# A routed second mixture whose first pass sums its rows from SBUF by one-hot matmuls, outside the loop, in place of a gather from DRAM

## The chip, the cores and the metric

The kernel runs on one core of a Trainium2 chip. The metric is the device time of one execution in microseconds; lower is better. Three executions of the kernel before took 1160.41 (the median), 1159.17 and 1161.32 us.

## The reference

Attention, then a mixture of experts with soft weights, then a mixture in which each token goes to two experts. Cut to what matters here:

```python
x = _attn_ref(q, k, v)          # 2 x 576 tokens of 512, 8 heads of 64, local and strided masks
x = _moe_ref(x, ...)            # 8 experts 512 -> 1024 -> 512, every token through every one
# _moe2_ref:
noisy_logits = x @ w_gate + np.log1p(np.exp(x @ w_noise)) * noise
top2 = np.argpartition(-noisy_logits, 2, axis=1)[:, :2]
top2_w = softmax of the two
for e in range(E):
    for k in range(2):
        mask = top2[:, k] == e
        h = np.maximum(x[mask] @ w1[e], 0.0)
        out[mask] += top2_w[mask, k, None] * (h @ w2[e])
```

N = 1152 tokens, D = 512, F = 1024, E = 8. Float32 throughout.

## The kernel before, in words

Every matmul operand that matters is split into a high part, rounded to fp32r, and a low part, the rest; a product is three matmuls (high x high, high x low, low x high). ScalarE makes the high parts, DVE the low ones. The tokens lie in 9 tiles of 128 (`TILES`), x1 = the first mixture's output of tile i in `acc[:, i, :]`.

**End of the first mixture.** The last expert runs as three groups of three tiles: `group1` (layer 1), `group2` (layer 2, psum banks 4 to 6), then DVE's `add_tile` adds it to `acc`. SP stores each finished tile into the DRAM tensor `x1rows`. Between layer-2 matmuls of the last two groups TensorE does, for tiles 0 to 7, the transposes of x1 (`x1_transpose`, T) and the logits of the second mixture (`logits2`, L); ScalarE copies the transposes (`x1_T`) and computes the noise's softplus.

**Routing.** DVE's `choose` finds the two best experts, first for tiles 0 to 5, then for tiles 6 to 8 (`ROUTED`), and writes `hotb`. TensorE's `count_before` sums with a triangle of ones each token's place within its expert (`rank`, psum bank 3). DVE's `find_first_slots` turns that into `place` and compares it with a row of 0 to 335 (`iotaS`), which gives `onehot`: token by slot, f16. `tell` and `tell_ids` multiply the one-hots with `told` (token number in two parts, a one, three parts of the weight): `meta` then holds each slot's token and weight.

**Passes.** The second mixture is a loop of passes, one expert (or a piece of it) of up to 336 (`GS`) slots each; how many there are and for which experts is computed on DVE into `tab`, which all queues load into registers; with this input there are 8. A pass gathers its 336 rows from `x1rows` with three indirect DMAs on POOL (L670), TensorE transposes them (L1840, `transpose_slots`), ScalarE and DVE split them into `x2hi` and `x2lo`. Layer 1 is 8 chunks of 12 matmuls of 336 columns (`layer1`, L1544 to L1546), layer 2 is 3 tiles of 24 matmuls of 512 (`layer2`, L1558 to L1560). In each pass the rows for the next are prepared: DVE's one-hots of the next expert (L1408 to L1412), TensorE's tell behind the third chunk (L1825), DVE's reading of it (L1335, L1336), the gather, and transposes ahead of the third tile of layer 2. DVE also splits w2 (four units of 1024 columns) and w1 (four) for the pass or the next. The queues are written out by hand, in program order on each engine; semaphores tie them.

**Ahead of pass 0** all of this stands outside the loop: 14 matmuls of no use for the result (`WARM_ROWS`, L1833) run while the first gather is under way; then 12 transposes, the tell of the weights, and the load of the number of passes. Engines that enter the loop load that number (`value_load`, L1848 on TensorE, L1404 on DVE), and DVE one expert per pass (L1407).

Of the kernel before, what the change touches and what calls it, by code (L numbers as in the profile page):

```python
# [39 lines left out]
NM = 6  # L40
BIG = 8192.0
# [29 lines left out]
WARM_START, WARM_FIRST, WARM_FROM, WARM_LOCAL, WARM_STRIDED, WARM_ROWS = 10, 6, 3, 1, 3, 14  # L71
# [10 lines left out]
def moe_stack_kernel(nc, q, k, v, moe_w_gate, moe_w1, moe_w2, moe2_w_gate, moe2_w_noise,  # L82
                     moe2_noise, moe2_w1, moe2_w2, out):
    ctx = ExitStack()
    with ctx:
# [135 lines left out]
        def over2(name, shape, dt):  # L221
            size = 4
# [32 lines left out]
        told = over2("told", [P, TILES, NM], BF16)  # L255

# [20 lines left out]
        gate2 = [t[:, 0:2 * TT * 2 * E].rearrange("p (i e) -> p i e", e=2 * E) for t in (psG, psH[2])]  # L277
        rank = psH[3][:, 0:(TILES + 1) * E].rearrange("p (i e) -> p i e", e=E)
# [41 lines left out]
        onehot_first = sem("onehot_first")  # L320
        onehot_ready, told_ready, rows_ready = sem("onehot_ready"), sem("told_ready"), sem("rows_ready")
        ids_summed, weights_summed, ysb_free = sem("ids_summed"), sem("weights_summed"), sem("ysb_free")
# [62 lines left out]
        def _(sp):  # L385
# [92 lines left out]
            for i in range(TILES):  # L478
                sp.wait_ge(acc_ready, (E - 1) * TILES + i + 1)
                sp.dma_start(x1rows[i * P:(i + 1) * P, :], acc[:, i, :]).then_inc(x1_stored, 16)  # L480
            sp.wait_ge(tab_ready, 1)
            for tt in range(TT):
                sp.wait_ge(xs_in[tt], 16)
# [6 lines left out]
            for tt in range(TT):  # L490
                sp.wait_ge(xs_in[tt], 16 * (passes + 1))
# [11 lines left out]
        def _(pool):  # L503
# [160 lines left out]
            pool.wait_ge(x1_stored, 16 * TILES)  # L664
# [10 lines left out]
            pool.wait_ge(rows_ready, 1)  # L675
            gather()
# [44 lines left out]
        def x1_bank(i):  # L721

            return (0, 1, 2, 0, 1, 2, 3, 0, 1)[i]
# [22 lines left out]
        def _(act):  # L746
# [204 lines left out]
            expert(PLAIN - 1, last=True)  # L951
            for i in range(TT, 2 * TT):
# [18 lines left out]
            x2_hi(1)  # L971
            act.wait_ge(tab_ready, 1)
            passes = act.value_load(tab[0:1, NP_:NP_ + 1], min_val=E, max_val=MAXPASS)
            with act.Fori(0, passes) as p:
# [7 lines left out]
                x2_hi(p + 2)  # L982

        @block.vector
        def _(dve):
# [178 lines left out]
            def find_first_slots(n, i0, i1):  # L1164
# [7 lines left out]
                for i in range(i0, i1):  # L1172
                    ins = dve.tensor_scalar(onehot[:, i, :], iotaS[:, :], place[:, i, 0:1], None, ALU.is_equal)
                ins.then_inc(onehot_ready if i1 == TILES else onehot_first, 1)
# [91 lines left out]
            def group(s, e, g, plain=False, last=False):  # L1266
# [60 lines left out]
            find_first_slots(0, *ROUTED[0])  # L1327
# [3 lines left out]
            find_first_slots(1, *ROUTED[1])  # L1331

# [10 lines left out]


# [4 lines left out]
            dve.wait_ge(ids_summed, 1)  # L1349
            link(dve.tensor_copy(got[:, :, 0:3], meta[:, :, 0:3]))  # L1350
            read_rows(link)

# [536 lines left out]
```

## Time and profile before

| | us |
|---|---|
| median of three executions | 1160.41 |
| the profiled execution | 1159.47 |
| its span | 1157.7 |
| TensorE busy | 1125.1 (97%) |
| DVE busy | 738.2 (64%) |
| ScalarE busy | 442.4 (38%) |
| GpSimd busy | 356.4 (31%) |

The profile is of one execution. Its span is the time from the first to the last instruction; the execution's own time is 1.8 us longer. The granted TensorE clock has a mean of 0.991 of full. Times in the trace count from the start of the span. A matmul's own duration overlaps the next one's, so the distance between starts is its cost in a stream. PE is TensorE, PEld its weight loads, ACT ScalarE, SP the queue that issues most DMAs; a q behind an engine's name (PEldq, DVEq, SPq) is its sequencer.

### The profile page before, as it was taken

What the parts mean: (1) busy time and instruction counts of PE and PEld (TensorE: products, weight loads), DVE (VectorE), ACT (ScalarE), POOL (GpSimd) and SP (SyncE); (2) the same over time, 40 slices, a digit from 0 to 9 for tenths busy, and PEclk for the clock granted to TensorE, in tenths of its full rate; (3) what the DMA queues carried; (4) which work ended last, traced back from release to release, by engine and by line L of the source; (5) the groups of instructions that cost most, each with busy time, mean ns of one, the idle gap of its engine ahead of it and who ended that gap; (6) DMA issues with size and microseconds to landing.
All of it is one profiled execution on the core that took longest, in us unless ns stands there. A gap on an engine that the chain in (4) does not pass through costs nothing.

```text
span 1157.7 us, 19447 instructions
## 1 busy us (share of the span) xinstructions
PE 1125.1 (97%) x6974; PEld 999.3 (86%) x6979; DVE 738.2 (64%) x1325; ACT 442.4 (38%) x936; POOL 356.4 (31%) x386
## 2 busy tenths in 40 slices
PE   7899999999999999999999999999998999999997
PEld 5578998889999899999899999899977888988885
DVE  5776546776866876775877687542147655666563
ACT  4882134333433433443443443321132333434332
POOL 3332365542433343343434244200002122222221
PEclk8999999999999999999999999999998999999999
DMA  7714001411311221231231120260005566655653
GB/s 180 189 43 157 23 1 55 128 37 56 110 55 39 90 73 37 83 94 44 71 93 38 55 74 19 73 227 20 28 28 168 146 169 187 183 168 151 177 142 75
DMA packets 120775, 109.52 MB, mean 95 GB/s; under 512 B 23712, under 2 KB 95392, under 8 KB 120704
## 3 DMA queue, kind: packets, MB, share of 16 engines
q1 hardware_dynamic: 113624, 93.53, 26.4%
q0 software_dynamic: 5904, 14.75, 5.9%
q8 instruction: 45, 0.74, 0.3%
q10 hardware_dynamic: 1176, 0.30, 0.1%
q14 instruction: 26, 0.21, 0.1%
HBM read 97.64 MB, written 10.91 MB: 94 GB/s over the span
## 4 chain that ended last, share of the span: by engine, by line
PE 91%; DVE 3%; ACT 2%; issue 1%; DMA 1%; POOL 1%; POOLq 0%; SPq 0%; DVEq 0%; ACTq 0%
PE bank L1730 8%; PE bank L1731 8%; PE bank L1732 8%; PE bank L1684 8%; PE bank L1688 7%; PE bank L1686 7%; PE bank L1558 7%; PE bank L1560 7%; PE bank L1559 7%; PE bank L1544 7%; PE bank L1545 6%; PE bank L1546 6%; ACT prs L774 1%; PE bank L1840 1%; PE bank L1761 1%
## 5 line engine op out<-in xcount | busy, mean ns | idle before, releaser
L1730 PE MATMUL bank<-w2hi,hS 128*128 128x512 f32 x432 | 168.5, 390 | 0.0
L1731 PE MATMUL bank<-w2lo,hS 128*128 128x512 f32 x432 | 168.4, 390 | 0.0
L1732 PE MATMUL bank<-w2hi,hS 128*128 128x512 f32 x432 | 168.1, 389 | 0.0
L622 POOL TENSOR_TENSOR s<-u,s 128x256 f32<-128x256 f32 (+1 forms) x48 | 38.7, 807 | 328.9 <-DVE u L1238 328.9
L1558 PE MATMUL bank<-w2hi,hhi 128*128 128x512 f32 (+1 forms) x336 | 132.9, 396 | 0.0
L1560 PE MATMUL bank<-w2hi,hlo 128*128 128x512 f32 (+1 forms) x336 | 131.4, 391 | 0.0
L1559 PE MATMUL bank<-w2lo,hhi 128*128 128x512 f32 (+1 forms) x336 | 131.3, 391 | 0.0
L1684 PE MATMUL bank<-xhi,wop 128*128 128x320 f32 (+1 forms) x384 | 115.1, 300 | 1.6 <-ACT s L883 1.2
L1686 PE MATMUL bank<-xlo,wop 128*128 128x320 f32 (+1 forms) x384 | 113.5, 296 | 0.0
L1688 PE MATMUL bank<-xhi,wop 128*128 128x320 f32 (+1 forms) x384 | 113.4, 295 | 0.0
L1034 DVE SCALAR_TENSOR_TENSOR hlo<-bank,hhi 128x336 fp32r<-128x336 f32 (+1 forms) x112 | 58.6, 523 | 72.6 <-ACT hhi L914 41.5
L1732 PEld LDWEIGHTS bank<-w2hi,hS 128*128 128x128 f32 x432 | 81.1, 188 | 17.2
L1730 PEld LDWEIGHTS bank<-w2hi,hS 128*128 128x128 f32 x432 | 81.1, 188 | 15.4
L1731 PEld LDWEIGHTS bank<-w2lo,hS 128*128 128x128 f32 x432 | 81.2, 188 | 15.1
L1226 DVE SCALAR_TENSOR_TENSOR hS<-s,hS 128x256 fp32r<-128x256 f32 (+1 forms) x96 | 91.7, 994 | 0.3 <-ACT hS L895 0.2
L1544 PE MATMUL bank<-x2hi,w1hi 128*128 128x336 f32 x256 | 82.4, 322 | 0.9 <-ACT x2hi L969 0.9
L692 POOL DMA_INDIRECT out_dram<-ysb,oslot x24 | 37.1, 1548 | 149.5 <-DVE ysb L1438 149.5
L1546 PE MATMUL bank<-x2hi,w1lo 128*128 128x336 f32 x256 | 81.8, 319 | 0.0
L1545 PE MATMUL bank<-x2lo,w1hi 128*128 128x336 f32 x256 | 81.7, 319 | 0.0
L864 ACT ACTIVATE wop<-wopf 128x1024 fp32r<-128x1024 f32 x48 | 51.0, 1062 | 79.4 <-POOL wopf L616 79.4
L1684 PEld LDWEIGHTS bank<-xhi,wop 128*128 128x128 f32 x384 | 72.6, 189 | 3.9 <-ACT s L883 1.4
L1560 PEld LDWEIGHTS bank<-w2hi,hlo 128*128 128x128 f32 (+1 forms) x336 | 60.5, 180 | 16.2
(259 smaller groups left out, 2694.9 us busy)
## 6 DMA issues: line engine op xcount, KB each, us to landing
w1p<-in_moe_w_dram SPq DMA_DIRECT2D x96, 256.0 KB, 3.4
w1raw<-in_moe_w_dram SPq DMA_DIRECT2D x44, 512.0 KB, 5.3
w2raw<-in_moe_w_dram SPq DMA_DIRECT2D x44, 512.0 KB, 5.1
w2p<-in_moe_w_dram SPq DMA_DIRECT2D x48, 256.0 KB, 3.0
qkraw<-in_q_dram SPq DMA_DIRECT2D x16, 144.0 KB
out_dram<-ysb POOLq DMA_DIRECT2D x3, 768.0 KB, 9.7
x1rows<-acc SPq DMA_DIRECT2D x9, 256.0 KB, 2.0
qkraw<-in_k_dram SPq DMA_DIRECT2D x14, 144.0 KB
```

Of the source, the lines that this page charges most:

```text
L1544: pe.matmul(bank[:, 0:n], wh, xh(c), start=(c == 0), stop=False)
L1545: pe.matmul(bank[:, 0:n], wh, xl(c), start=False, stop=False)
L1546: ins = pe.matmul(bank[:, 0:n], wl, xh(c), start=False, stop=(c == DC - 1))
L1558: pe.matmul(psY[tt][0:rows, :], hh, w2hi[:, f, :], start=(f == 0), stop=False)
L1559: pe.matmul(psY[tt][0:rows, :], hh, w2lo[:, f, :], start=False, stop=False)
L1560: ins = pe.matmul(psY[tt][0:rows, :], hl, w2hi[:, f, :], start=False, stop=(f == FC - 1))
L1684: pe.matmul(bank[:, 0:h], hi[:, c, :], x[0][:, c, :], start=(start and c == 0), stop=False, skip_group_check=not start)
L1686: pe.matmul(bank[:, 0:h], hi[:, c, :], x[1][:, c, :], start=False, stop=False, skip_group_check=not start)
L1688: ins = pe.matmul(bank[:, 0:h], lo[:, c, :], x[0][:, c, :], start=False, stop=(c == 1), skip_group_check=not start)
L1730: pe.matmul(y[:, :], hh, w2hi[:, f, :], start=(p == 0 and fi == 0), stop=False)
L1731: pe.matmul(y[:, :], hh, w2lo[:, f, :], start=False, stop=False)
L1732: ins = pe.matmul(y[:, :], hl, w2hi[:, f, :], start=False, stop=(p == POS - 1 and fi == 1))
```

## The change

The first pass no longer gathers. Its transposed rows are sums over the tokens: x2T chunk c = sum over tiles of x1[:, chunk c] (stationary) times a one-hot of 336 columns (moving). x1 is split for this in SBUF: the high part is an fp32r copy by ScalarE (`x1_high`, into `w1raw` and, for tile 8, the place of `ysb`), the low part is written by DVE over `acc` itself (`x1_low`), once that tile's transposes and its store to `x1rows` are done. A second set of one-hots in fp32r (`onehotR`) is the moving operand. `slots_of` issues the two matmuls of a tile and chunk: 9 x 4 x 2 = 72, into banks 4, 5, 6 and 1.

48 of them (tiles 0 to 5) are placed ahead of tile 8's choice, around its transposes and logits; `count_before(0)` moves into the last layer 2. 24 follow tile 8's one-hots. `tell_ids`, the 14 warming matmuls, the first gather and its 12 transposes, and the separate tell of the weights go away.

The first pass is written out ahead of the loop (`one_pass(0, True)`), which now runs from 1. In it the tell for pass 0's own ids and weights stands behind the first chunk, the table `tab` is only waited for before the fourth chunk, the next pass's one-hots are made on DVE behind the second hidden chunk, and the tell for the next pass stands behind the fifth chunk (`TELL_FIRST` = 4) instead of the third. On DVE the weights' chain moves ahead of the counting of passes, and the reading of the ids behind it. SP's wait for the three gathered blocks becomes a wait for the last slot sum.

The diff, cut to its core:

```diff
+TELL_FIRST, TELL = 4, 2
...
+        onehotR = over2("onehotR", [P, TILES, GS], F32R)
+        x1w = sb("x1w", [P, TILES - 1, D], F32R, w1raw_at)
+        x1y = sb("x1y", [P, D], F32R, xs_at + 4 * TT * D)
+        accR = sb("accR", [P, TILES, D], F32R, acc_at)
...
+        psX2 = [banks[4], banks[5], banks[6], banks[1]]
...
@@ block.sync
             sp.wait_ge(tab_ready, 1)
-            for tt in range(TT):
-                sp.wait_ge(xs_in[tt], 16)
+            sp.wait_ge(xs_transposed, 1)
...
@@ block.gpsimd
-            pool.wait_ge(rows_ready, 1)
-            gather()
...
@@ block.scalar
+            act.wait_ge(w1lo_ready, (PLAIN + 1) * WU)
+            for i in range(2 * TT):
+                x1_high(i)
             noise_exp(0, 0, 2 * TT)
             softplus(0, 1)
+            x1_high(2 * TT)
             x1_T(2 * TT)
             x1_T(2 * TT + 1)
+            x1_high(2 * TT + 1)
             noise_exp(1, 2 * TT, TILES - 1)
             x1_T(TILES - 1)
+            x1_high(TILES - 1)
...
+            for c in range(DC):
+                if c < DC - 1:
+                    act.wait_ge(x2T_summed, c + 1)
+                else:
+                    act.wait_ge(xs_transposed, 1)
+                act.activation(x2hi[:, c, :], psX2[c][:, 0:GS], ACT.Copy).then_inc(x2hi_ready, 1)
+            one_pass(0)
...
@@ block.vector
+            def x1_low(i):
+                dve.wait_ge(x1hi_ready, i + 1)
+                dve.wait_ge(x1_transposed, i + 1)
+                if i < 2 * TT:
+                    dve.wait_ge(x1_stored, 16 * 2 * TT)
+                else:
+                    dve.wait_ge(x1_late[i - 2 * TT], 16)
+                dve.tensor_tensor(accR[:, i, :], acc[:, i, :], x1hi(i).bitcast(F32), ALU.subtract
+                                  ).then_inc(x1lo_ready, 1)
...
+                        if tt == 1:
+                            for i in range(2 * TT):
+                                x1_low(i)
+                            choose(0, *ROUTED[0])
                         if tt == TT - 1:
-                            choose(0, *ROUTED[0])
+                            x1_low(2 * TT)
+                            x1_low(2 * TT + 1)
+                            find_first_slots(0, *ROUTED[0])
...
-            find_first_slots(0, *ROUTED[0])
+            first_onehots(*ROUTED[0])
+            x1_low(TILES - 1)
             choose(1, *ROUTED[1])
...
                     hidden_lo(PLAIN * G * FC + p * FC + f + 1, f, psH[f % 4], GS)
-                    if f == 2:
+                    if first and f == 1:
+                        next_onehots(p)
+                    if f == (TELL_FIRST if first else TELL):
...
@@ block.tensor
-                    {1: steps((T, 7)), 3: steps((L, 6)), 5: steps((L, 7))}))
+                    {1: steps((T, 7)), 3: steps((L, 6), (C, 0)), 5: steps((L, 7))}))
...
-            for i in range(WARM_ROWS):
-                pe.matmul(psY[0][:, :], w1hi[:, 0, 0:P], w1hi[:, 0, 0:512], start=True, stop=True)
+            def slots_of(i, c, first, last):
+                for k, x1 in enumerate((x1hi(i), accR[:, i, :])):
+                    ins = pe.matmul(psX2[c][:, 0:GS], x1[:, c * P:(c + 1) * P], onehotR[:, i, :],
+                                    start=(first and k == 0), stop=(last and k == 1))
+                return ins
+            for i in range(2 * TT):
+                pe.wait_ge(x1lo_ready, i + 1)
+                pe.wait_ge(onehotR_ready, i + 1)
+                slots_of(i, 0, i == 0, False)
+                if i == TT - 1:
+                    T(TILES - 1)
+            L(TILES - 1)
+            for c in range(1, DC):
+                for i in range(2 * TT):
+                    slots_of(i, c, i == 0, False)
+                    if c == 2 and i == TT - 1:
+                        C(1)
+            pe.wait_ge(x1lo_ready, TILES)
+            pe.wait_ge(onehotR_ready, TILES)
+            for c in range(DC):
+                for i in range(2 * TT, TILES):
+                    ins = slots_of(i, c, False, i == TILES - 1)
+                ins.then_inc(x2T_summed if c < DC - 1 else xs_transposed, 1)
...
-            with pe.Fori(0, passes) as p:
+                    if first and f == 3:
+                        pe.wait_ge(tab_ready, 1)
...
+                    if first and f == 0:
+                        pe.wait_ge(told_ready, 1)
+                        pe.wait_ge(onehot_ready, 1)
+                        tell(0, NM, ids_summed)
-                    if f == 2:
+                    if f == (TELL_FIRST if first else TELL):
                         pe.wait_ge(onehot_ready, p + 2)
                         tell(0, NM, ids_summed)
...
+            one_pass(0, True)
+            passes = pe.value_load(tab[0:1, NP_:NP_ + 1], min_val=E, max_val=MAXPASS)
+            with pe.Fori(1, passes) as p:
+                one_pass(p)
```

How the instructions stand on TensorE between the last layer 2 and pass 0, before. L1808 is `tell_ids`, L1833 the warming matmuls, L1840 the transposes of the gathered rows, L1825 the tell of the weights:

```order
L1808 MATMUL bank<-told,onehot 128x3 x2
L1808 MATMUL bank<-told,onehot 80x3
L1808 MATMUL bank<-told,onehot 128x3 x2
L1808 MATMUL bank<-told,onehot 80x3
L1833 MATMUL bank<-w1hi 128x512 x14
L1840 MATMUL bank<-ident,xs 128x128 x8
L1840 MATMUL bank<-ident,xs 128x80 x4
L1825 MATMUL bank<-told,onehot 128x3 x18
L1825 MATMUL bank<-told,onehot 80x3 x9
L1848 TENSOR_LOAD tab
```

After, at the end of the last layer 2 (L1631 to L1633) and behind it. L1888 is `slots_of`, L1827 tile 8's transposes, L1834 its logits:

```order
L1633 MATMUL bank<-w2hi,hlo 128x512
L1888 MATMUL bank<-onehotR,x1w 128x336
L1888 MATMUL bank<-onehotR,accR 128x336
L1888 MATMUL bank<-onehotR,x1w 128x336
L1888 MATMUL bank<-onehotR,accR 128x336
L1888 MATMUL bank<-onehotR,x1w 128x336
L1888 MATMUL bank<-onehotR,accR 128x336
L1827 MATMUL bank<-ident,acc 128x128 x4
L1888 MATMUL bank<-onehotR,x1w 128x336
L1888 MATMUL bank<-onehotR,accR 128x336
L1888 MATMUL bank<-onehotR,x1w 128x336
L1888 MATMUL bank<-onehotR,accR 128x336
```

Instead of an empty queue behind the last layer 2, six slot matmuls stand ahead of tile 8's transposes; six more follow ahead of its logits, and 36 behind them, with the ranks of tiles 6 to 8 in their middle.

On DVE, from the four x2 splits to the head of pass 0, before:

```order
L1396 TENSOR_TENSOR x2lo<-bank,x2hi 128x336 x4
L1401 COPY got<-bank 128x3x3
L1402 TENSOR_REDUCE wnext<-got 128x3
L1404 TENSOR_LOAD tab
L1404 ISA x2
L1406 UNCONDITIONAL_BRANCH
L1406 ISA
L1407 TENSOR_LOAD tab
L1407 ISA x2
L1408 ISA
L1408 TENSOR_SCALAR here<-place,off 128x9
```

After, from the last steps of reading the ids (L1398 to L1445) to the one-hots for the next pass (L1470):

```order
L1398 TENSOR_TENSOR hasf<-got,spare 128x3
L1399 TENSOR_TENSOR hasf<-hasf,spare 128x3
L1400 TENSOR_TENSOR onext<-rowf,hasf 128x3
L1445 TENSOR_REDUCE wnext<-got 128x3
L1067 SCALAR_TENSOR_TENSOR hlo<-bank,hhi 128x336
L1063 TENSOR_TENSOR w2lo<-w2raw,w2hi 128x1024
L1067 SCALAR_TENSOR_TENSOR hlo<-bank,hhi 128x336
L1466 TENSOR_LOAD tab
L1466 ISA x2
L1467 ISA
L1467 TENSOR_SCALAR here<-place,off 128x9
L1470 TENSOR_SCALAR onehot<-iotaS,here 128x336 x9
```

The next pass's one-hots stood at the head of the pass, ahead of every hidden chunk; they now stand behind two hidden chunks and a split of w2, and the whole counting of passes and reading of ids lies between the x2 splits and the first hidden chunk.

## Rows read from the trace of the kernel before

**Rows 1.** The page's chain that ended last, shares of the span by engine

```profile
PE 91%; DVE 3%; ACT 2%; issue 1%; DMA 1%; POOL 1%; POOLq 0%; SPq 0%; DVEq 0%; ACTq 0%
```

**Rows 2.** Timeline of TensorE, 863 to 882: start, us, engine, line, operation, [idle before]

```profile
863.26 0.40 PE L1560 MATMUL bank<-w2hi,hlo 128*128 128x512 f32 x1
...
864.50 0.66 PE L1754 MATMUL bank<-ident,acc 128*128 128x128 f32 x4 [0.53 <-DVE acc L1139]
865.84 1.06 PE L1761 MATMUL bank<-wg,x1T 128*128 128x16 f32 x8 [0.69 <-ACT x1T L833]
...
869.28 0.20 PE L1790 MATMUL bank<-hotb,tri 128*128 128x24 bf16 x1 [1.85 <-DVE hotb L1161]
...
881.19 0.39 PE L1544 MATMUL bank<-x2hi,w1hi 128*128 128x336 f32 x1 [0.93 <-ACT x2hi L969]
```

**Rows 3.** Timeline of DVE, 867 to 921, same columns

```profile
867.41 0.18 DVE L1145 TENSOR_TENSOR noisy<-tL,noise 128x24 f32<-128x24 f32 x1 [1.03 <-ACT tL L846]
...
870.10 0.74 DVE L1173 TENSOR_SCALAR onehot<-iotaS,place 128x336 f16<-128x336 f16 x3
870.75 0.16 DVE L1346 TENSOR_SCALAR npass<-bank 128x8 f32<-128x8 f32 x1
...
872.00 0.16 DVE L1353 COPY sums<-npass 128x8 f32<-128x8 f32 x1
...
874.98 0.42 DVE L1370 TENSOR_SCALAR wtop<-wtop 128x9 f32<-128x9 f32 x1
...
878.17 0.16 DVE L1340 TENSOR_TENSOR hasf<-got,spare 128x3 f32<-128x3 f32 x1
...
884.71 2.04 DVE L1411 TENSOR_SCALAR onehot<-iotaS,here 128x336 f16<-128x336 f16 x9
...
886.77 0.50 DVE L1034 SCALAR_TENSOR_TENSOR hlo<-bank,hhi 128x336 fp32r<-128x336 f32 x1
887.19 1.21 DVE L1030 TENSOR_TENSOR w2lo<-w2raw,w2hi 128x1024 fp32r<-128x1024 f32 x1
...
920.21 0.19 DVE L1412 COPY told<-wparts 128x27 bf16 x1
```

**Rows 4.** Line 670, the gathers: ns min/median/max, first and last start; then landing

```profile
L670 POOL DMA_INDIRECT xs<-x1rows,rnext x27: 898/1215/1630, 873.0 to 1128.5; - x27
...
DMA to landing us min/median/max: 3.2/5.7/7.8
```

**Rows 5.** Busy time by stretch: us, PE, PEld, DVE, ACT, POOL, PEclk, DMA, GB/s

```profile
865.00:870.00 5.00, 2.01 (x32) 1.69 (x30) 3.40 (x23) 1.21 (x4) 0.00 (x0) 0.82 0.14 52
870.00:875.00 5.00, 4.11 (x18) 3.33 (x19) 4.21 (x24) 0.00 (x0) 1.74 (x2) 0.50 0.07 11
```

**Rows 6.** Timeline of TensorE, first chunks of pass 0

```profile
883.01 0.48 PE L1546 MATMUL bank<-x2hi,w1lo 128*128 128x336 f32 x1
883.29 0.48 PE L1544 MATMUL bank<-x2hi,w1hi 128*128 128x336 f32 x1
```

**Rows 7.** Timeline of TensorE, layer 2 of pass 0 into pass 1

```profile
898.52 0.39 PE L1558 MATMUL bank<-w2hi,hhi 128*128 128x512 f32 x1
...
916.14 0.32 PE L1544 MATMUL bank<-x2hi,w1hi 128*128 128x336 f32 x1
...
917.99 0.32 PE L1544 MATMUL bank<-x2hi,w1hi 128*128 128x336 f32 x1
...
921.70 0.95 PE L1825 MATMUL bank<-told,onehot 128*128 128x6 bf16 x27
922.51 0.40 PE L1544 MATMUL bank<-x2hi,w1hi 128*128 128x336 f32 x1
```

**Rows 8.** Line 480, the stores of x1rows

```profile
DMA to landing us min/median/max: 2.0/2.0/3.9
```

**Rows 9.** Line 1407, DVE's sequencer: load of the next expert

```profile
L1407 DVEq TENSOR_LOAD <-tab x8: 303/308/327, 883.3 to 1116.8; - x8
```

**Rows 10.** Line 1849, TensorE's sequencer: the loop's branch

```profile
L1849 PEldq COMPARE_BRANCH  x8: 76/208/241, 912.1 to 1145.4; - x8
```

More of the change, by code:

```diff
@@ L663, in _ @@
             pool.memset(hotb[:, ROUTED[0][1]:, :], 0.0).then_inc(iota_ready, 1)
-            pool.wait_ge(x1_stored, 16 * TILES)
+            pool.wait_ge(x1_stored, 16 * 2 * TT)
+            for i in range(TILES - 2 * TT):
+                pool.wait_ge(x1_late[i], 16)
             def gather():
@@ L969, in x2_hi, with one_pass @@
                     act.activation(x2hi[:, c, :], psH[c][:, 0:GS], ACT.Copy).then_inc(x2hi_ready, 1)
[L971 to L974, printed above, removed]
+            def one_pass(p):
                 for f in range(FC):
@@ L1342, in other_rows @@
                 links(dve.tensor_tensor(onext[:, :], rowf[:, :], hasf[:, :], ALU.add))
+            dve.wait_ge(dexp_ready, 1)
+            link(dve.tensor_scalar(wtop[:, 2, :], wtop[:, 1, :], 1.0, EPS, ALU.add, ALU.add))
+            link(dve.reciprocal(wtop[:, 2, :], wtop[:, 2, :]))
+            link(dve.tensor_tensor(wtop[:, 3, :], wtop[:, 1, :], wtop[:, 2, :], ALU.mult))
+            for kk in range(TOP):
+                link(dve.tensor_tensor(wall[:, kk, :, :], hot[:, kk, :, :], spread(wtop[:, 2 + kk, :], 2, E), ALU.mult))
+            link(dve.tensor_tensor(wall[:, 0, :, :], wall[:, 0, :, :], wall[:, 1, :, :], ALU.add))
+            for m in range(3):
+                link(dve.tensor_copy(wparts[:, :, m, :], wall[:, 0, :, :]))
+                if m < 2:
+                    link(dve.tensor_tensor(wall[:, 0, :, :], wall[:, 0, :, :], wparts[:, :, m, :], ALU.subtract))
+            dve.tensor_copy(told[:, :, 3:NM], wparts[:, :, :, 0]).then_inc(told_ready, 1)
+            for c in range(DC):
+                dve.wait_ge(x2hi_ready, c + 1)
+                dve.tensor_tensor(x2lo[:, c, :], psX2[c][:, 0:GS], x2hi[:, c, :].bitcast(F32), ALU.subtract
+                                  ).then_inc(x2lo_ready, 1)
             counts = rank[:, TILES, :]
@@ L1440, in _ @@
                 assert loops[0] == LOOP_LINKS
+                loops[0] = 0
+            dve.wait_ge(tab_ready, 1)
+            one_pass(0, True)
+            passes = dve.value_load(tab[0:1, NP_:NP_ + 1], min_val=E, max_val=MAXPASS)
+            with dve.Fori(1, passes) as p:
+                one_pass(p)
         @block.tensor
@@ L1801, in count_before @@
                 ins.then_inc(rank_ready, 1)
-            def tell_ids(i0, i1):
-                for i in range(i0, i1):
-                    for tt in range(TT):
-                        r = SROWS[tt]
-                        ins = pe.matmul(meta[0:r, tt, 0:3], onehot[:, i, tt * P:tt * P + r], told[:, i, 0:3],
-                                        start=(i == 0 and tt == 0), stop=(i == TILES - 1), skip_group_check=True)
-                if i1 == TILES:
-                    ins.then_inc(ids_summed, 1)
-            count_before(0, *ROUTED[0])
-            T(TILES - 1)
-            L(TILES - 1)
-            pe.wait_ge(onehot_first, 1)
-            tell_ids(*ROUTED[0])
-            count_before(1, *ROUTED[1])
+            T, L, C = x1_transpose, logits2, count_before
+            last = PLAIN - 1
+            group1(last, 0, {2: lambda: pe.wait_ge(acc_ready, LAST * TILES + BLOCKS[1][0] // P + 1)})
+            group2(last, E - 1, 0)
+            group1(last, 1)
+            group2(last, E - 1, 1, {0: steps((T, 0), (T, 1), (T, 2)), 1: steps((L, 0), (L, 1), (L, 2))})
+            pe.wait_ge(x_back_lo, 2)
+            group1(last, 2)
+            group2(last, E - 1, 2, None,
+                   ({7: steps((T, 3), (T, 4), (T, 5))},
+                    {2: steps((L, 3)), 3: steps((L, 4)), 4: steps((L, 5)), 6: steps((T, 6))},
+                    {1: steps((T, 7)), 3: steps((L, 6), (C, 0)), 5: steps((L, 7))}))
             def tell(m0, m1, ready):
```

89 lines of the change are left out of this document (40 added, 49 removed).

## The prediction

> **What bounds the kernel now.** I read the chain of waits first: TensorE is 91% of it [rows 1]. The one long stretch where the chain leaves TensorE lies between the first mixture's last tile (tile 8) and the first pass of the second mixture, so I read TensorE's timeline there. The last layer-2 matmul starts at 863.26 and the first layer-1 matmul of pass 0 at 881.19 [rows 2], 17.9 us later, and between them one thing waits for another: transposes of tile 8 at 864.50, its logits 865.84, the choice on DVE from 867.41 [rows 3], ranks 869.28 [rows 2], one-hots from 870.10 [rows 3], ids, then the gather, which takes 3.2 to 7.8 us to land [rows 4]; pass 0 waits for its last block and four transposes more. The clock follows: TensorE was busy for 2.01 of the 5 us from 865, and the next 5 were granted 0.50, the 1.2 GHz level [rows 5]. The first chunks of pass 0 run there again, with starts 0.28 us apart [rows 6] instead of 0.154 (12 matmuls of 336 columns in 917.99-916.14 = 1.85) [rows 7].
>
> So the change must be read in this stretch, and its worth is how much earlier layer 2 of pass 0 starts than 898.52 [rows 7]: from there every pass is TensorE back to back, and the seven later ones keep their code.
>
> **Removed.** The gather of pass 0, its 12 transposes, the 14 warming matmuls, the early ids and their wait, and the register load ahead of pass 0. All lie inside the 17.9 us, none has a price of its own.
>
> **Added on TensorE: 72 matmuls.** One-hot times high and low part of x1: 9 tiles x 4 chunks x 2, each 128x128 stationary, 336 columns of fp32r moving. That is the form of layer 1, so 0.154 us each: 11.1 us. 48 need only tiles 0 to 5.
>
> 1. The ranks of tiles 0 to 5 move into the last layer 2: 12 small matmuls, by the tell's 27 in 922.51-921.70 = 0.81 us [rows 7] 0.03 each, 0.36 us. They were free behind layer 2, now they push it: slot sums start at 863.26+0.23+0.36 = 863.85, tile 8's accumulation ends 0.36 late.
> 2. Six slot matmuls to 864.8, tile 8's transposes at 864.50+0.36 = 864.86 (0.45 of TensorE), six more to 866.2. The logits may start 1.34 after the transposes (865.84-864.50), at 866.2: no loss. They occupy 0.8. The choice starts 1.57 later (867.41-865.84), 867.8, and its ranks are possible after 869.28-867.41 = 1.87, at 869.7.
> 3. TensorE meanwhile does 18 slot matmuls: 867.0+2.8 = 869.8. The ranks go there; the one-hots start 0.82 later (870.10-869.28), 870.65. TensorE does 18 more: to 872.8. The last 24, which need tile 8's one-hots (due 871.3), run to 872.8+3.7 = 876.5.
> 4. Layer 1 of pass 0 starts at **876.5**, 4.7 us earlier, if DVE keeps up, and at full clock, since TensorE has no pause above some 0.2 us.
>
> **DVE, the cover that gets thin.** New work: 9 low parts of x1 (128x512; the 1024-wide split takes 1.21 [rows 3], half of it 0.6) and 9 fp32r one-hots. Low parts 0 to 7 and the first six one-hots fit into its idle time during the last layer 2. Tile 8's low part waits for the store of x1rows (2.0 median, 3.9 at most [rows 8]): 864.9+2.0 = 866.9, plus 0.6 = 867.5, just ahead of the choice at 867.8; behind it on DVE stands the whole choice, so a 3.9 landing would cost 1.6. ScalarE's high part of tile 8 is one copy of a tile, less than the 1.34 that transposes and copy take together; it runs while TensorE sums and does the logits, 866.2 to 867.0 and on, so I give it nothing.
>
> The price of an fp32r one-hot is not in the trace. Lower end 0.22 (870.75-870.10 for three f16 ones [rows 3]), upper end 0.42 (336 fp32r columns out of a bank: 887.19-886.77). I take 0.22, the same operation. The difference of 0.6 for three falls on DVE only. The Trainium skill (VectorE: DVE Perf Modes, "What auto-detection actually checks") gives the widest mode to one-source work with all operands 16-bit and half of it to fp32; by it an estimate from its rates for 336 columns makes the new ones 0.09 us dearer each than the f16 ones, and the sum 0.3 us worse; no row here has the fp32 form.
>
> From 870.65: fp32r one-hots 0.65, f16 one-hots 0.65, the weights' chain 878.17-874.98 = 3.2, so 875.1; then the four x2lo, bound by the sums: the last sum ends 876.7, ScalarE and DVE some 0.45 each (as hlo, 0.42), 877.6. TensorE needs the fourth chunk at 876.5+9x0.154 = 877.9: fits. Next on DVE: counts and reading of the ids at most 1.25 (872.00-870.75), table and offsets 874.98-872.00 = 3.0 (881.7 with the counts; TensorE asks for the table before its fourth chunk, at 882.9), other rows and weights 0.8; 882.7. Then hlo 0.42, a w2 split 1.2, hlo 0.42, 884.7; the next pass's one-hots 886.77-884.71 = 2.1 and 0.3 before them: 887.1. The register load ahead of them (it starts at 883.3 [rows 9], the one-hots at 884.71, and 0.3 of that is the step between, so 1.1) is issued behind queued work and hidden.
>
> TensorE reaches the tell behind the fifth chunk at 876.5+5x1.85+0.8 = 886.6, so it waits 0.5 us. **DVE is late next**: whatever delays it from here on is paid one for one.
>
> 5. Layer 2 starts at 876.5+8x1.85+2x0.81+0.5 = 893.4, against 898.52: 5.1 us. The new hand-offs in steps 1 to 4 are not free either; I take 0.2 off for them: **4.9 us**.
>
> **Later waits.** The next rows are asked for near 892.5, behind three more splits and three hlo; three gathers of 1.2 each on POOL [rows 4] start their last at 895.5, which lands 5.7 later at 901.2, 7.8 at worst 903.3; the transposes come 11.0 after layer 2 starts (two thirds of 916.14-898.52 less the transposes' 1.1) [rows 7], at 904.4. Covered, by 1.1 us in the worst landing. At the loop's entry, now between passes 0 and 1, DVE pays one more load, 1.1; in pass 1 the one-hots were told at 920.21 plus 0.2 [rows 3] and the tell began at 921.70 [rows 7], so 1.3 of slack covers it. TensorE's sequencer passed its loop branch at 912.1 [rows 10] while layer 1 followed at 916.14: 4.0 us of lead cover its load. w1raw is refilled some 1.5 us later and used 10 us after that: nothing.
>
> **Sum.** The profiled execution took 1159.47 (span 1157.7 plus 1.8 around it); less 4.9 is 1154.6. The median of the runs is 0.94 above that execution: **1155.5 us**. About 0.2% (2.3 us) is what a measurement of this kernel can tell from no change.
>
> **Rivals.**
>
> A. *DVE sets pass 0.* One-hots at 0.42 (+0.6), the late landing of tile 8's store (up to +1.6), or the register load not hidden (+1.1), singly or two together: the tell waits 1.4 to 3 instead of 0.5. Gain 2.5 to 4, time 1156.4 to 1157.9. For: DVE has no idle time left from 870 to 893. Against: each alone stays under 1.6. Chance 0.2.
>
> B. *The clock dips for some chunks.* If small matmuls and waits around tile 8 let it fall as before, the price is 0.126 per matmul of 336 columns; 20 to 35 of them leave a gain of 0.5 to 2.3: 1158.1 to 1160. Against: TensorE's idle pieces shrink from microseconds to tenths. Chance 0.07.
>
> C. *Slower: the slot sums run at the slow clock throughout.* Place: the stretch 864 to 876. Each costs 0.28 [rows 6], 72 of them 9.1 us more; layer 1 starts at 885.6. Less the 4.9: 4.2 slower, 1164.6. It decides when the mean distance passes 0.154+4.9/72 = 0.22. For it stands only that the clock fell at this place. Against: full-clock streams of the same form stand before and after. Chance 0.03.
>
> D. *The loop's entry stalls.* COMPARE_BRANCH takes 0.08 to 0.24 [rows 10] and TensorE never stopped for it at a back edge, but the first entry used to be hidden in the long wait. It costs only what passes the 4.0 us of lead: a stall of 6.4 would leave a gain of 2.5 (1157.9), and one above 8.9 makes the kernel slower. Chance 0.03, 0.01 of it slower. The Trainium skill (Runtime: NRT & Kernel Launch, "Instruction fetch mechanics") says that a taken branch out of the fetched window waits for a DMA; the back edges show none of it on TensorE.
>
> E. *More than forecast.* If DVE is never late and hand-offs are free, the gain is 5.5 to 6.5, 1154 to 1155. Nothing else is left on the path that the change could take off. Chance 0.1.
>
> **Chances.** The forecast (gain 4 to 5.5) 0.57, A 0.2, E 0.1, B 0.07, C 0.03, D 0.03. Faster by over 0.2%: forecast, E, A: 0.87, and 0.02 of D: 0.89. Within: B and a rest of D, 0.07. Slower: C and D's worst, 0.04. The range runs from 1153.4 (gain 6 and a run 1 us under its median) to 1158.2 (the end of A).
>
> **What would show it.** The first slot matmul near 863.9, the 72 at 0.154 with PEclk 1.00 from 865 to 885; layer 1 of pass 0 near 876.5; one wait of some 0.5 us for onehot behind the fifth chunk; layer 2 near 893; later passes as long as before, no wait at the loop's entry. Wrong would be: a clock under 0.9 there, a wait for xs in pass 0, a tell that waits over 1.4 us (A), or a gap before pass 1 (D).

## The result, and the profile after

The changed kernel takes 1155.9 us (median of five executions, 1154.58 to 1158.99) against 1160.41: ratio 0.9964, 95% interval 0.9951 to 0.9977, so 4.2 us faster (2.7 to 5.7).

TensorE's share of the chain of waits, from the page after (to be held against [rows 1]), with the busy times:

```profile
PE 1133.1 (98%) x6998; PEld 1007.2 (87%) x6998; DVE 745.9 (64%) x1342; ACT 447.6 (39%) x945; POOL 353.6 (31%) x383
...
PE 92%; DVE 3%; ACT 2%; issue 1%; DMA 1%; POOL 1%; SPq 0%; POOLq 0%; DVEq 0%; ACTq 0%
```

**How to lay the two traces over each other.** The profiled execution after has a span of 1157.2, only 0.5 less than before, and took 1158.99, the longest of its five. The difference lies ahead of the change. First mixture and attention are the same code, but this execution has stretches there at a lower granted clock that the one of before has not: windows of 5 us after; the columns are start:end, us, TensorE busy (records), granted clock, DMA share, GB/s.

```profile
50.00:55.00 5.00, 3.05 (x28) 0.76 0.76 209
55.00:60.00 5.00, 5.00 (x24) 0.56 0.28 88
90.00:95.00 5.00, 5.00 (x37) 0.66 0.00 0
820.00:825.00 5.00, 5.00 (x20) 0.66 0.12 45
```

So I count from a marker: GpSimd's first index table, which waits for a layer-1 matmul of the first mixture and stands some 23 us ahead of the end of the last layer 2. GpSimd's timeline, before and after:

```profile
840.50 0.42 POOL L652 IOTA iotaS<- 128x336 f16 x1 [95.33 <-PE bank L1546]
```

```profile
844.76 0.42 POOL L665 IOTA iotaS<- 128x336 f16 x1 [96.89 <-PE bank L1619]
```

All that stands behind it is 4.26 us later after than before, for no reason of the change; times of the trace after, less 4.26, compare with the prediction's. From the marker to the end of the span it was 317.2 us (1157.7-840.50) and is 312.4 (1157.2-844.76): **4.8 us less**, against the 4.9 of the forecast.

TensorE after, from the end of the last layer 2 (L1633) over the slot sums (L1888), tile 8's transposes (L1827), logits (L1834) and ranks (L1850) to layer 1 (L1617), the two tells (L1881), layer 2 (L1631), the transposes of pass 1's rows (L1916) and pass 1. Columns: start, us, engine, line, operation, tiles, idle time before and its releaser.

```profile
868.12 0.32 PE L1888 MATMUL bank<-onehotR,x1w 128*128 128x336 f32 x1
868.27 0.32 PE L1888 MATMUL bank<-onehotR,accR 128*128 128x336 f32 x1
...
869.13 0.66 PE L1827 MATMUL bank<-ident,acc 128*128 128x128 f32 x4
...
870.54 1.00 PE L1834 MATMUL bank<-wg,x1T 128*128 128x16 f32 x8
...
874.25 0.19 PE L1850 MATMUL bank<-hotb,tri 128*128 128x24 bf16 x1
...
880.94 0.32 PE L1617 MATMUL bank<-x2hi,w1hi 128*128 128x336 f32 x1
...
882.82 0.95 PE L1881 MATMUL bank<-told,onehot 128*128 128x6 bf16 x27
...
891.50 0.95 PE L1881 MATMUL bank<-told,onehot 128*128 128x6 bf16 x27 [0.21 <-DVE told L1471]
...
897.96 0.40 PE L1631 MATMUL bank<-w2hi,hhi 128*128 128x512 f32 x1
...
908.88 1.32 PE L1916 MATMUL bank<-ident,xs 128*128 128x128 f32 x12
...
915.63 0.32 PE L1617 MATMUL bank<-x2hi,w1hi 128*128 128x336 f32 x1
```

Where [rows 2] had 17.9 us between the last layer 2 and pass 0, there is now one row of slot sums behind another. Less 4.26, the first stands at 863.86 (forecast 863.9), the transposes at 864.87 (864.9), the logits at 866.28 (866.2), the ranks at 869.99 (869.7), layer 1 at 876.68 (876.5), layer 2 at 893.70 (893.6 with the 0.2 for hand-offs). No row but the second tell has an idle time. The clock of [rows 5] is gone as well; the same stretch in windows after:

```profile
865.00:870.00 5.00, 5.00 (x32) 1.00 0.01 5
870.00:875.00 5.00, 5.00 (x39) 1.00 0.14 51
875.00:880.00 5.00, 5.00 (x34) 1.00 0.00 2
880.00:885.00 5.00, 5.00 (x56) 1.00 0.00 0
885.00:890.00 5.00, 5.00 (x34) 1.00 0.46 138
890.00:895.00 5.00, 4.79 (x53) 1.00 0.93 322
```

DVE after: the low part of tile 8 (L1223), the one-hots (L1206 fp32r, L1211 f16), the x2 splits (L1417), the next pass's one-hots (L1470).

```profile
871.25 0.69 DVE L1223 TENSOR_TENSOR accR<-acc,x1y 128x512 fp32r<-128x512 f32 x1 [0.70 <-DMA x1rows<-acc]
872.04 0.18 DVE L1178 TENSOR_TENSOR noisy<-tL,noise 128x24 f32<-128x24 f32 x1
...
875.05 1.00 DVE L1206 TENSOR_SCALAR onehotR<-iotaS,place 128x336 fp32r<-128x336 f16 x3
875.97 0.73 DVE L1211 TENSOR_SCALAR onehot<-iotaS,place 128x336 f16<-128x336 f16 x3
...
879.52 0.91 DVE L1417 TENSOR_TENSOR x2lo<-bank,x2hi 128x336 fp32r<-128x336 f32 x2
...
881.62 0.51 DVE L1417 TENSOR_TENSOR x2lo<-bank,x2hi 128x336 fp32r<-128x336 f32 x1 [0.42 <-ACT x2hi L1010]
...
889.30 2.04 DVE L1470 TENSOR_SCALAR onehot<-iotaS,here 128x336 f16<-128x336 f16 x9
```

The store did hold tile 8's low part (0.70 idle), and the part was done just as the choice became possible.

### The profile page after: what moved, and what is told of

Same layout as the page of the kernel before. It is cut to its first block, busy times and chain, and to the rows that moved or that the text cites. A ratio compares the mean times of both kernels' runs of the same rounds, so it can differ in the third digit from the quotient of the medians.

```text
span 1157.2 us, 19458 instructions
## 1 busy us (share of the span) xinstructions
PE 1133.1 (98%) x6998; PEld 1007.2 (87%) x6998; DVE 745.9 (64%) x1342; ACT 447.6 (39%) x945; POOL 353.6 (31%) x383
## 4 chain that ended last, share of the span: by engine, by line
PE 92%; DVE 3%; ACT 2%; issue 1%; DMA 1%; POOL 1%; SPq 0%; POOLq 0%; DVEq 0%; ACTq 0%
PE bank L1803 8%; PE bank L1804 8%; PE bank L1805 8%; PE bank L1757 8%; PE bank L1759 7%; PE bank L1761 7%; PE bank L1631 7%; PE bank L1633 7%; PE bank L1632 7%; PE bank L1617 6%; PE bank L1619 6%; PE bank L1618 6%; PE bank L1888 1%; ACT prs L787 1%; PE bank L1916 1%
## 5 line engine op out<-in xcount | busy, mean ns | idle before, releaser
L1631 PE MATMUL bank<-w2hi,hhi 128*128 128x512 f32 (+1 forms) x336 | 133.7, 398 | 0.0
L1633 PE MATMUL bank<-w2hi,hlo 128*128 128x512 f32 (+1 forms) x336 | 131.9, 392 | 0.0
L1617 PE MATMUL bank<-x2hi,w1hi 128*128 128x336 f32 x256 | 81.8, 320 | 0.0
L1633 PEld LDWEIGHTS bank<-w2hi,hlo 128*128 128x128 f32 (+1 forms) x336 | 60.8, 181 | 16.4
```

The lines of the kernel that those rows point to most:

```text
L1617: pe.matmul(bank[:, 0:n], wh, xh(c), start=(c == 0), stop=False)
L1631: pe.matmul(psY[tt][0:rows, :], hh, w2hi[:, f, :], start=(f == 0), stop=False)
L1633: ins = pe.matmul(psY[tt][0:rows, :], hl, w2hi[:, f, :], start=False, stop=(f == FC - 1))
```

## The experiments

Twelve runs, ten of edited kernels and two of kernels as they were, each timed beside the kernel before on its chip (median of before 1160.9 to 1161.6 in the four groups). The executions differ ahead of the marker: it stands between 839.4 and 845.1 in fourteen profiles. So the table gives the medians and, more finely, distances from the marker in each profile: to layer 1 and layer 2 of pass 0, to layer 1 of pass 1 and to the end of the span.

| kernel | L1 p0 | L2 p0 | L1 p1 | end | median (n) | ratio to before [95%] |
|---|---|---|---|---|---|---|
| before | 40.69 | 58.02 | 75.64 | 317.2 | 1160.41 | |
| e12 before again | 40.75 | 58.08 | 75.69 | 317.2 | 1161.28 (11) | 1.0003 [0.9994, 1.0013] |
| after | 36.18 | 53.20 | 70.87 | 312.4 | 1155.90 (5) | 0.9964 [0.9951, 0.9977] |
| e1 after again | 36.18 | 53.21 | 70.84 | 312.4 | 1155.44 (5) | 0.9961 [0.9947, 0.9975] |
| e4 sums all late | 42.60 | 59.62 | 77.24 | 318.7 | 1163.72 (10) | 1.0018 [1.0007, 1.0030] |
| e3 24 sums more | 39.82 | 56.85 | 74.47 | 316.1 | 1159.60 (10) | 0.9986 [0.9976, 0.9997] |
| e6 high part only | 35.05 | 51.97 | 69.59 | 311.2 | 1155.17 (5) | 0.9949 [0.9930, 0.9967] |
| e5 pass 0 out of the loop | 40.15 | 55.93 | 73.55 | 315.1 | 1159.34 (10) | 0.9989 [0.9980, 0.9998] |
| e11 the same again | 40.10 | 57.42 | 75.03 | 316.4 | 1158.86 (11) | 0.9985 [0.9975, 0.9994] |
| e9 before, 20 warming | 40.60 | 57.92 | 75.54 | 317.2 | 1161.86 (11) | 1.0004 [0.9994, 1.0015] |
| e2 tell a chunk later | 36.18 | 52.82 | 71.12 | 312.5 | 1156.47 (10) | 0.9966 [0.9954, 0.9978] |
| e7 one-hots earlier | 36.17 | 53.03 | 71.66 | 313.3 | 1156.81 (8) | 0.9965 [0.9951, 0.9980] |
| e8 e7, more warming early | 36.16 | 53.02 | 71.70 | 313.2 | 1156.37 (12) | 0.9962 [0.9950, 0.9975] |
| e10 e7, rows read earlier | 36.15 | 53.02 | 70.67 | 312.0 | 1156.62 (5) | 0.9963 [0.9949, 0.9976] |

**e1: the changed kernel again**, for a profile beside the first.

> The changed kernel again, nothing edited. In its first profile layer 1 of pass 0 started 880.94 us into the span, but everything from 70 us on was already 4.3 us later than in the profile of the kernel before, with two short stretches of half clock in the attention stage (63 to 70 and 101 to 104 us) that the kernel before did not show. Theory 1: those stretches come and go between executions and have nothing to do with the change; a profile without them has a span of about 1153 us and starts pass 0's layer 1 at 876.7. Theory 2: the change brings them about; then most executions have them, and times gather near 1158.5. Executions with a mean granted clock of 0.994 should take 1154.5 to 1156, those at 0.989 1158 to 1159.

The span is 1151.8, the marker stands at 839.41, and from there on the two profiles agree within 0.03 us. The clock stretches at 50 and 90 are not there. They come and go between executions of one kernel; the 4.8 us behind the marker do not.

**e4: all 72 slot sums behind tile 8's ranks.** Is the gain the cover?

```diff
-            for i in range(2 * TT):
-                ...
-                slots_of(i, 0, i == 0, False)
-                if i == TT - 1:
-                    T(TILES - 1)
+            T(TILES - 1)
             L(TILES - 1)
-            for c in range(1, DC):
+            C(1)
+            for c in range(DC):
...
```

> All 72 slot matmuls behind the ranks of tile 8, none ahead of or among its transposes and logits. Theory (the 48 early ones fill TensorE's waits for tile 8's choice, and the end of the 72 sets pass 0): tile 8's ranks run near 869.8 (in a profile without upstream dips), then 72 x 0.154 = 11.1 us, so layer 1 starts near 881.1, 4.4 us later than in the changed kernel, about 1160. If the clock also falls in the idle stretch before them, up to 24 matmuls at 0.28 add 3 us. Rival (DVE's chain, not TensorE, sets the start of pass 0): at most 2 us later.

The gap is back, and with it the lower clock. TensorE of e4 at the ranks and in the first sums behind them:

```profile
873.68 0.20 PE L1850 MATMUL bank<-hotb,tri 128*128 128x24 bf16 x1 [2.37 <-DVE hotb L1194]
...
874.52 0.48 PE L1888 MATMUL bank<-onehotR,x1w 128*128 128x336 f32 x1
874.80 0.48 PE L1888 MATMUL bank<-onehotR,accR 128*128 128x336 f32 x1
```

Windows of e4; the columns behind start:end and us are the busy time of TensorE, its weight loads, DVE, ScalarE and GpSimd, then granted clock, DMA share, GB/s:

```profile
865.00:870.00 5.00, 3.72 (x22) 2.74 (x20) 3.66 (x13) 0.58 (x2) 0.00 (x0) 1.00 0.06 22
870.00:875.00 5.00, 2.38 (x16) 2.29 (x17) 3.59 (x22) 1.33 (x5) 0.00 (x0) 0.67 0.08 30
875.00:880.00 5.00, 5.00 (x24) 5.00 (x23) 3.67 (x17) 0.00 (x0) 0.00 (x0) 0.65 0.02 5
```

Layer 1 comes 6.4 us later than after, and 1.9 later than before: the same matmuls are slower than the gather when nothing is done in the wait. Two things make up the 6.4. In the changed kernel 30 of the 72 sums stand ahead of tile 8's ranks, 30 x 0.154 = 4.6 us (18 more run while DVE makes tile 8's one-hots, in e4 as well). And the first 16 sums of e4 run at the lower clock: from 873.81 to 878.44 they take 4.6 us instead of 2.5, so 2.2 more. The ranks come 0.4 sooner. By this the clock alone is more than the 1.9 that e4 loses at layer 1 to the kernel before.

**e3: 24 matmuls of the same form more**, ahead of the last 24 sums, into a bank that is overwritten.

> The changed kernel with 24 matmuls more of the slot sums' form ahead of the last 24 slot sums, into a bank that the next sum's start overwrites; the result is the same. Theory (TensorE sets the start of pass 0): 24 x 0.154 = 3.7 us later at the first layer-1 matmul of pass 0 (39.9 behind the marker on GpSimd instead of 36.2), and 3.2 to 3.7 on the whole, since DVE's lateness of some 0.5 at the tell is absorbed. Rival (DVE sets the tell, the slot sums are cover): the first layer-1 matmul moves, but layer 2 of pass 0 by under 2 us. If the price of a slot matmul is what the profile shows, the median is near 1158.7 to 1159.2.

3.64 us at layer 1 (24 x 0.152) and 3.7 at the end. The second tell still waits 0.22: that wait is not absorbed, since DVE's work ahead of it, from the x2 splits on, follows the last slot sums and moves along (the tell stands 10.57 us behind layer 1, 10.56 after).

**e6: the high part of x1 alone**, 36 matmuls fewer; pass 0 computes with x1 rounded to its high part, the low part is left out.

```diff
-                for k, x1 in enumerate((x1hi(i), accR[:, i, :])):
-                    ins = pe.matmul(psX2[c][:, 0:GS], x1[:, c * P:(c + 1) * P], onehotR[:, i, :],
-                                    start=(first and k == 0), stop=(last and k == 1))
+                ins = pe.matmul(psX2[c][:, 0:GS], x1hi(i)[:, c * P:(c + 1) * P], onehotR[:, i, :],
+                                start=first, stop=last)
```

> The changed kernel with slot sums of the high part of x1 alone: 36 matmuls fewer, and pass 0 works on x1 rounded to its high part (the low part is left out). DVE still makes the low parts and the f32r one-hots. Theory (DVE is next behind TensorE, by about half a microsecond): the first layer-1 matmul comes at most 1 us earlier than 36.2 behind the marker, since tile 8's one-hots and x2lo hold it, or comes earlier and the tell waits for onehot by as much more; layer 2 of pass 0 moves by under 1 us, the whole by 0.3 to 1. Rival (TensorE alone sets it): 36 x 0.154 = 5.5 us earlier. Third: the new waits of TensorE let its clock fall, and the kernel is slower than the changed one by 1 to 2 us.

1.13 us at layer 1 and 1.2 at the end, for 5.5 us less work: a floor lies there. TensorE and then DVE of e6:

```profile
875.72 0.32 PE L1887 MATMUL bank<-onehotR,x1y 128*128 128x336 f32 x1
877.91 0.39 PE L1617 MATMUL bank<-x2hi,w1hi 128*128 128x336 f32 x1 [1.87 <-DVE x2lo L1417]
```

```profile
877.14 0.20 DVE L1413 COPY told<-wparts 128x27 bf16<-128x27 bf16 x1
877.26 1.74 DVE L1417 TENSOR_TENSOR x2lo<-bank,x2hi 128x336 fp32r<-128x336 f32 x4
```

The x2 splits stand in DVE's queue behind the weights' chain. However few the sums, no more than 1.1 us is to be had ahead of layer 1 as that queue stands.

**e5 and e11: the kernel before with pass 0 written out ahead of the loop**, on ScalarE, DVE and TensorE, with nothing else changed. TensorE's part:

```diff
-            passes = pe.value_load(tab[0:1, NP_:NP_ + 1], min_val=E, max_val=MAXPASS)
-            with pe.Fori(0, passes) as p:
+            def one_pass(p):
...
+            one_pass(0)
+            passes = pe.value_load(tab[0:1, NP_:NP_ + 1], min_val=E, max_val=MAXPASS)
+            with pe.Fori(1, passes) as p:
+                one_pass(p)
```

> The kernel before with its first pass written out ahead of the loop and nothing else: gather, early ids, warming matmuls as they were. Theory (leaving the loop is free): TensorE's sequencer is 4 us ahead at the loop's entry, DVE's extra load of 1.1 us stays inside its 1.3 us of slack; same time as before within 0.5 us. One gain is possible, since DVE loads one register less ahead of pass 0. Rival (the loop's entry costs a stall now that nothing hides it): 1 us or more slower, with a gap on TensorE between passes 0 and 1.

> The kernel before with pass 0 written out ahead of the loop, unchanged from its first run, for a second profile and more times. Theory (what it saves beside the register load is the second half-clock stretch, and that is tied to the loop's start): the stretch is absent again in the 15 us behind tile 8's choice, layer 2 of pass 0 follows layer 1 by 15.8 us, and the kernel is 1.3 to 2 us faster than before. Rival (chance decides that stretch, as it does those upstream): it is there in this profile, layer 2 follows by 17.3, and only the register load of 0.5 us is the saving of the edit.

TensorE of before and of e11, from the tell of the weights to layer 1:

```profile
879.32 0.95 PE L1825 MATMUL bank<-told,onehot 128*128 128x3 bf16 x27
881.19 0.39 PE L1544 MATMUL bank<-x2hi,w1hi 128*128 128x336 f32 x1 [0.93 <-ACT x2hi L969]
```

```profile
879.39 0.95 PE L1832 MATMUL bank<-told,onehot 128*128 128x3 bf16 x27
880.79 0.39 PE L1551 MATMUL bank<-x2hi,w1hi 128*128 128x336 f32 x1 [0.46 <-DVE x2lo L1399]
```

1.87 us became 1.40 (1.88 in e12 and e9, 1.41 in e5): entering the loop there cost 0.47. Which engine's register load it is, the edit doesn't tell, since all three leave the loop. From the marker e5 ends 2.1 us sooner than before and e11 0.8. In e5 the second stretch at the lower clock, which [rows 6] shows in the first chunks, is absent, and layer 2 follows layer 1 by 15.78 us; in e11, the same code, it is there, and it is 17.32. Windows of e5 (columns as for e4) and of e11 (of the engines TensorE alone):

```profile
885.00:890.00 5.00, 4.75 (x31) 4.79 (x32) 3.80 (x17) 2.70 (x6) 0.00 (x0) 1.00 0.61 204
```

```profile
880.00:885.00 5.00, 4.54 (x28) 0.71 0.48 158
885.00:890.00 5.00, 5.00 (x54) 0.95 0.97 329
```

By their ratios the two medians are 1.3 and 1.7 us under before, with intervals that reach down to 0.2 and 0.7: more than the 0.5 of the loop's entry, which e11's interval excludes. Whether leaving the loop makes that stretch rarer can't be told from two profiles; the medians speak for it.

**e12 and e9: before again, and before with 20 instead of 14 warming matmuls.** Is the second stretch tied to the start of the loop, or to how warm TensorE is kept?

> The kernel before, unchanged, for a second profile. Theory (the second half-clock stretch is tied to the loop's start): it is there again, layer 2 of pass 0 starts 17.3 us behind its layer 1 and 58.0 behind the marker. Rival (chance): it is absent, 15.8 and 56.5. Ratio 1.000, interval within 0.0015.

> The kernel before with 20 instead of 14 warming matmuls behind the ids of pass 0 (loop and gather as they were). Theory: what leaving the loop saved beside 0.5 us of register load is the second half-clock stretch of 3.4 us around the first tell (882 to 885); if more warming matmuls, which run while TensorE waits for the gather, prevent it, layer 2 of pass 0 starts some 1.5 us earlier behind the marker (against 58.0 before) and the kernel gains 1 to 2 us, near 1159.5. Rival: that stretch comes from the weak activity of the first chunks and the wait at the register, not from the gather's wait: nothing moves, or the extra matmuls delay pass 0 by up to 0.9 and the kernel is the same or slower.

Both have the stretch: layer 2 follows layer 1 by 17.33 and 17.32. Warming in the wait for the gather does not prevent it; it comes behind the end of that wait. It was in all three profiles with pass 0 in the loop, in one of two without, and in none of the nine with the slot sums, which have pass 0 outside the loop as well. No kernel here sums with pass 0 inside the loop, so which of the two keeps that stretch away stays open.

**e2: the next pass's tell one chunk later** (`TELL_FIRST` 4 to 5), so that it doesn't wait for DVE.

> The tell for the next pass behind the sixth chunk of the first pass instead of the fifth. Theory (DVE is late there by 0.5 us and nothing else is): TensorE's wait of 0.5 us for the one-hots goes away, since DVE has them 1.85 us before they are asked for; 0.5 us faster than the changed kernel, about 1155.0. Rival (what the tell no longer waits for is waited for later): the reading of the ids and the gather come some 1 us later, land behind the transposes' place, and the time is the same or up to 1 us more.

**e7: the next pass's one-hots behind the first hidden chunk** (`f == 0` for `f == 1`).

> The changed kernel with the next pass's one-hots on DVE behind the first chunk of a pass instead of the second. Theory: TensorE's wait of 0.2 to 0.5 us at the second tell of pass 0 goes, the gather is asked for at the same time or 0.3 earlier, and layer 2 of pass 0 starts 0.2 to 0.5 us earlier; 1155.0 median. Rival: the one-hots then stand ahead of the second chunk's split or hlo, which TensorE waits for instead: no gain or up to 0.5 slower, in pass 0 or in every pass.

The tell no longer waits in either, and layer 2 of pass 0 comes 0.39 and 0.18 us sooner than in e1; pass 1 comes 0.28 and 0.82 later. GpSimd of after, then of e7, and TensorE at e7's transposes:

```profile
897.49 1.19 POOL L685 DMA_INDIRECT xs<-x1rows,rnext  x1 [51.39 <-DVE rnext L1394]
898.98 0.95 POOL L685 DMA_INDIRECT xs<-x1rows,rnext  x1 [0.30 <-issue]
900.23 1.39 POOL L685 DMA_INDIRECT xs<-x1rows,rnext  x1 [0.30 <-issue]
```

```profile
893.15 1.19 POOL L685 DMA_INDIRECT xs<-x1rows,rnext  x1 [51.97 <-DVE rnext L1394]
894.65 1.90 POOL L685 DMA_INDIRECT xs<-x1rows,rnext  x1 [0.30 <-issue]
896.85 1.94 POOL L685 DMA_INDIRECT xs<-x1rows,rnext  x1 [0.30 <-issue]
```

```profile
905.58 0.50 PE L1916 MATMUL bank<-ident,xs 80*128 80x80 f32 x4 [0.76 <-DMA xs<-x1rows,rnext]
```

From issue to landing, the three blocks after, then in e7:

```profile
DMA to landing us min/median/max: 3.9/4.8/5.7
```

```profile
DMA to landing us min/median/max: 4.3/6.8/8.7
```

The rows are asked for 52.73 and 53.31 us behind the marker, 0.58 later in e7 for another order on DVE; the second and third issue take 1.9 us instead of 0.95 and 1.39. The last block is asked for 1.5 us later and takes 8.7 us to land (896.85+8.7 = 905.55, where TensorE's wait ends) instead of at most 5.7, so it lands behind the point where it is used. After, that point lies some 3.7 us behind the landing, by an estimate from the same rows; the 1.1 that the forecast kept was for a landing of 7.8, and e7's is longer still.

**e10: e7, and DVE reads the next rows behind the fourth chunk instead of the fifth** in pass 0 (`TELL_FIRST - 1`).

> The kernel with the early one-hots, where DVE also reads the next rows behind the low part of the fourth chunk instead of the fifth in pass 0. In the version with early one-hots alone the rows were read at 52.24 behind the marker (892.08 to 839.84) and the last block of the gather held the transposes for 0.76 us. Theory (the late gather is DVE's queue, not TensorE's tell): rows read 1.5 us sooner, near 50.7, the transposes wait for nothing, layer 2 of pass 0 stays at 53.0 and layer 1 of pass 1 comes at 70.6 to 70.7, against 70.84 in the changed kernel and 71.66 with early one-hots alone: 0.2 us faster than the changed kernel, which the median can't tell. Rival: the gather's blocks then meet the weights' transfers at a worse time (1.9 us each on GpSimd) and are waited for all the same: 71 or more.

Pass 1 at 70.67, 0.2 us ahead of the changed kernel, no wait for the rows. The trace shows it from the marker on (312.0 against 312.4); the median can't. No version beats the changed kernel by what a measurement can tell.

**e8: e7 with two warming matmuls for one at each place of the attention stage's local part.**

> The kernel with the early one-hots, and two instead of one warming matmul at each place of the attention stage's local part. Theory: the executions with a mean granted clock of 0.989 (two stretches at the half clock in the attention stage, some 4 us) become rarer or vanish, and the extra matmuls cost under 1 us there: the spread of the runs shrinks from 4 to some 2 us, and the median is equal or up to 1 lower. Rival: the dips come whatever these matmuls do, and the kernel is 0 to 2 us slower by their own time.

The runs spread over 3.6 us (4.4 in the changed kernel's five), three of twelve at a mean clock of 0.990. The clock stretches ahead of the marker are not tamed by this.

## Why the prediction was right, point by point

- **The bound.** "From there every pass is TensorE back to back": right. The forecast's order on TensorE stood within 0.3 us at each of its steps; what it lost it lost by tenths at the small groups (ranks 0.3 late), which the 0.2 for hand-offs covered. The firm agreement is that of the stretch behind the marker, 4.8 us against 4.9. That the median, 1155.9, came within 0.4 of the 1155.5 forecast is in part luck, since the five executions spread over 4.4 us. Layer 1 came 4.5 us earlier than before against 4.7, layer 2 4.8 against 4.9.
- **The price of a slot sum.** 0.154 (starts at 868.12 and 868.27 and on), confirmed by e3's 0.152. Rival C, sums at the slow clock, falls for the changed kernel; in e4, where the sums don't cover the wait, it came true for 16 of the 72, with starts 0.28 us apart.
- **The clock.** At 1.00, the 2.4 GHz level, in each window from 865 to 895; in the kernel before it was 0.50, the 1.2 GHz one, behind a window with 2.01 us of work in 5. Rival B falls.
- **The fp32r one-hots.** Here the forecast took the wrong end: 0.31 each (1.00 us for three, the next start 0.92 behind), not 0.22; the f16 ones take 0.22. The difference of 0.09 is what the Trainium skill (VectorE: DVE Perf Modes, "What auto-detection actually checks") gave as an estimate: half the widest mode's rate where an operand is fp32. By the measurement the rule was right against my choice of "the same operation". It cost nothing in the sum, by luck: the weights' chain behind them took 2.9 us (876.62 to 879.52) instead of 3.2, as much as the three one-hots were dearer.
- **Tile 8's store.** Waited for until 866.99 (forecast 866.9), the low part took 0.69 and the choice began at 867.78 (867.8).
- **DVE late next.** The next pass's one-hots ended at 887.08 (889.30+2.04 less 4.26; forecast 887.1); TensorE reached the second tell 10.56 us behind layer 1, where 10.06 is work (5 x 1.85 + 0.81), so it was 0.5 late, as forecast. The timeline names 0.21 of it as idle, the rest are the small steps of the hand-off. e7 and e2 show it from the other side: without that wait layer 2 comes 0.2 to 0.4 sooner. Rival A, a wait of 1.4 to 3 us, falls. But DVE's lateness there is no fixed point in time: e3 shows that it moves with the sums. What is fixed to the choice on DVE, the weights' chain ahead of the x2 splits, holds layer 1 only from 1.1 us sooner on (e6).
- **Later waits.** The rows are asked for at 893.23 (forecast 892.5), the third gather starts at 895.97 (895.5), the transposes stand at 904.62 (904.4), no wait; pass 1 directly behind. Rival D, a stall at the loop's entry, falls: no idle time stands before pass 1's layer 1, nor in e5 or e11. The Trainium skill (Runtime: NRT & Kernel Launch, "Instruction fetch mechanics") speaks of a fetch behind a taken branch whose target is out of the fetched window; no run here shows TensorE waiting for one.
- **What the forecast had wrong without harm.** "None has a price of its own" of what is removed: the entry of the loop had one, 0.47 us between the weights' tell and layer 1 (e11). It lay inside the 17.9 us that the forecast replaced as a whole, so the sum didn't suffer. And the range's slow end, 1158.2, is called the end of A, which stands at 1157.9; nothing accounts for the 0.3.

Of the 4.8 us, then, 0.5 is the loop's entry (e5, e11). Some 1.5 more is what the second stretch at the lower clock took from the first chunks (17.33 less 15.78); e5 lacks that stretch without any sums, so it may belong to either half of the change. Held against e5 and e11, which leave the loop but gather, the sums are worth 2.7 and 4.0 us from the marker, and 2.9 and 2.4 by the ratios. So most of the gain, in each of these readings, is summing in the wait instead of gathering, and leaving the loop has between 0.8 and 2.1. That the sums lie in the wait is worth 6.4 us (e4 less after), more than the whole gain.

## What to carry to other kernels

A gather behind a late choice can be replaced by matmuls with one-hots that cost more work, if most of them need only what is known before the choice; behind the choice they made this kernel slower by 1.9 us at pass 0 (e4). What fills the wait keeps the clock too: of the 6.4 us between the two placements, 2.2 are the clock's. When a chain of 17 us is taken out, lay both traces over each other at an event ahead of the change: the spans differed by 0.5 us and the stretch by 4.8.

## What the runs showed of the hardware that was not expected

- Stretches of TensorE at the lower clock come in some executions of a kernel and not in others at the same place of the same code: 50 to 60 us in 8 of 14 profiles, 5 to 15 in 9, 90 to 95 in 4, and behind the gather in e11 but not in e5. The marker stands up to 5.7 us apart in these profiles, more than the change is worth: earliest in e1, which has none of these stretches, latest in e5, which has most.
- The second indirect DMA's issue on GpSimd took 0.95 us in e10 and after and 1.9 in e2 and e7, for the same block. What it met is not shown. It wasn't a busier DMA: the DMA share around it was 1.02 after (898.50 to 900.00) and 0.81 in e7 (894.15 to 896.60).
